# A chunked recurrent scan that runs into a gated MLP: another order for the sync engine's transfers, and for the seam between the two

**Profile.** One profiled execution on the slowest core, in us unless ns is written; L12 is line 12 of the kernel. 1 busy time (PEld: TensorE's weight loads), 2 busy tenths in 40 slices (PEclk: granted clock), 3 DMA queues, 4 the chain that ended last, 5 costly groups with the idle time before them and its releaser, 6 DMA issues.

```text
span 2339.4 us, 52543 instructions
## 1 busy us (share of the span) xinstructions
PE 2192.0 (94%) x22030; PEld 1987.3 (85%) x22030; DVE 748.6 (32%) x1172; ACT 446.7 (19%) x705; POOL 492.0 (21%) x695
## 2 busy tenths in 40 slices
PE   2788888878999999999999999999999999999999
PEld 1777787867888888899999999999999999999998
DVE  7364644331222222532222222222222222222222
ACT  0121212122222222211111111111111111111111
POOL 5343533234222223230300300300300300300000
PEclk9999988988999999999999999999999999999999
DMA  3555544322000000010100100100100100100000
GB/s 81 100 106 99 103 91 99 71 57 57 14 14 13 22 0 22 29 50 0 50 0 0 50 0 0 50 0 0 49 0 0 49 0 0 40 0 0 11 22 34
DMA packets 216079, 81.09 MB, mean 35 GB/s; under 512 B 180736, under 2 KB 200192, under 8 KB 215936
## 3 DMA queue, kind: packets, MB, share of 16 engines
q1 hardware_dynamic: 160016, 71.10, 12.9%
q10 hardware_dynamic: 55920, 7.87, 2.2%
HBM read 66.34 MB, written 12.58 MB: 34 GB/s over the span
## 4 chain that ended last, share of the span: by engine, by line
PE 78%; SPq 7%; POOL 7%; DMA 3%; issue 3%; DVE 1%; ACT 0%; ACTq 0%; DVEq 0%; POOLq 0%
PE pair L1818 41%; PE pair L1830 34%; POOL tt L736 3%; POOL tt_tmp L731 3%; PE pair L1505 2%; SPq L446 2%; SPq L475 1%; SPq L484 1%; SPq L506 1%; DMA l_in<-l_scratch 1%; DMA l_scratch<-lm 1%; DMA z_scratch<-zz 1%; SPq L435 0%; SPq L464 0%; POOL zz L739 0%
## 5 line engine op out<-in xcount | busy, mean ns | idle before, releaser
L1830 PE MATMUL pair<-e_dn,h_hi 128*128 128x320 f32 x3072 | 680.1, 308 | 0.0
L1818 PE MATMUL pair<-x_hi,e_up 128*128 (+1 forms) x1920 | 625.4, 391 | 0.0
L1373 DVE SCALAR_TENSOR_TENSOR h_lo<-pair,h_hi 128x512 fp32r<-128x512 f32 x384 | 265.5, 691 | 958.7 <-ACT h_hi L999 958.4
L1830 PEld LDWEIGHTS pair<-e_dn,h_hi 128*128 128x128 f32 x3072 | 529.1, 188 | 30.0 <-issue 0.5
L1830 PE MATMUL pair<-e_dn,h_lo 128*128 128x320 f32 x1536 | 474.6, 309 | 0.0
L1818 PE MATMUL pair<-x_lo,e_up 128*128 (+1 forms) x1152 | 453.6, 394 | 0.0
L999 ACT ACTIVATE h_hi<-pair 128x512 fp32r<-128x512 f32 x384 | 230.0, 599 | 1146.3 <-PE pair L1818 1146.3
L1818 PEld LDWEIGHTS pair<-x_hi,e_up 128*128 128x128 f32 x1920 | 360.6, 188 | 66.0
L1830 PEld LDWEIGHTS pair<-e_dn,h_lo 128*128 128x128 f32 x1536 | 288.3, 188 | 0.0
L1818 PEld LDWEIGHTS pair<-x_lo,e_up 128*128 128x128 f32 x1152 | 216.2, 188 | 33.4
L695 POOL CAST e_up<-stage 128x512 fp32r<-128x512 f32 x48 | 29.4, 613 | 839.1 <-PE pair L1830 812.7
(11 more groups left out here) (165 smaller groups left out, 2043.8 us busy)
## 6 DMA issues: line engine op xcount, KB each, us to landing
stage<-in_moe_w_dram SPq DMA_DIRECT2D x96, 128.0 KB, 2.7
stage<-in_moe_w_dram SPq DMA_DIRECT2D x64, 160.0 KB, 2.9
w_ext<-in_w_T_dram SPq DMA_DIRECT2D x48, 80.0 KB
x_raw<-in_b_T_dram SPq DMA_DIRECT2D x24, 160.0 KB
x_raw<-in_k_T_dram SPq DMA_DIRECT2D x24, 160.0 KB
a_raw<-in_a_T_dram SPq DMA_DIRECT2D x24, 160.0 KB
w_chk<-in_w_dram SPq DMA_DIRECT2D x16, 240.0 KB, 6.5
uv_s<-in_v_dram ACTq DMA_DIRECT2D x24, 160.0 KB, 4.4
```

Source lines behind the costliest of these rows:

```text
L1373: dve.scalar_tensor_tensor(out=h_lo[:, fc % 2, :], in0=h_bank[fc % 4][:, :], scalar=0.0, in1=h_hi[:, fc % 2, :].bitcast(F32), op0=ALU.max, ...
L1818: last = pe.matmul(bank[:, :], weights[:, wt, cols], x[:, xt, at], start=(i == 0), stop=(i == len(parts) - 1))
L1830: last = pe.matmul(acc_bank[j][:, 0:DM], h[:, fc % 2, cols], weights[:, part, fc, :], start=(fc == 0 and i == 0), stop=(fc == chunks - 1 a ...
```

**Old kernel.**

- median of 3 runs: 2334.48 us (2334.14 to 2341.46)
- the profiled execution, its time: 2341.1 us
- its span: 2339.4 us
- mean granted TensorE clock: 0.978
- PE busy: 2192.0 us (94%)
- DVE, ACT, POOL busy: 748.6, 446.7, 492.0 us

**Reference program.**

```python
def attn(r, k, v, w, a, b):                  # 4 batches, 8 heads, 768 steps, 40 wide
    state = zeros(B, H, 40, 40)
    for t in range(768):
        y[:, :, t] = r_t @ state
        Sa = state @ a_t
        state = state * w_t - outer(Sa, b_t) + outer(v_t, k_t)

x = attn(...) as 3072 x 320
xn = x / sqrt(mean(x * x) + 1e-6) * rms_g
x2 = (silu(xn @ w_gate) * (xn @ w_val)) @ w_out          # 320 -> 1536 -> 320
P = exp(x2 @ w_gate8 - max); 8 rounds of row and column normalising
out = sum over 8 experts of P[:, e] * (relu(x2 @ w1[e]) @ w2[e])   # 320 -> 1024 -> 320
```

**Change tried.** In SyncE's loop the order of the transfers becomes: y of the chunk before, store of T and Z, loads of a and x, store of L, fetch of T, fetch of L, fetches of Z, load of w, the check of w. Before, it was: store of T and Z, x, check, T, the first Z, y, L out and in, the other Z, a, w. VectorE scales x in two halves, one on either side of `close_t32`, and `x_ready` counts halves. GpSimd splits an early weight piece ahead of the solve instead of behind it. At the seam, VectorE makes the diagonal matrices ahead of the last `mask_ruv` pair and normalises between its halves; TensorE spreads ahead of the second `make_ruv`; the MLP's first product goes to the banks that y does not hold, and the wait for y moves to the second product; the splits of two pieces move from ahead of the MLP's first `h_lo` to behind it.

```diff
@@ -252,7 +252,7 @@
 
         pairs = [ctx.enter_context(nc.psum_tensor(f"pair{i}", [P, 1024], F32)) for i in range(4)]
         acc_bank = [pairs[i // 2][:, 512 * (i % 2):512 * (i % 2) + 512] for i in range(4)]
-        h_bank = [pairs[2 + i // 2][:, 512 * (i % 2):512 * (i % 2) + 512] for i in range(4)]
+        h_bank = [pairs[3 - i // 2][:, 512 * (i % 2):512 * (i % 2) + 512] for i in range(4)]
         p_lm, p_w, p_u, p_t = pairs
 
         pe_lm, pe_bk, pe_w, pe_u, pe_ut, pe_ds, pe_st, pe_ruv, pe_y, pe_m, pe_t32, pe_z32, pe_m2, pe_z12 = (
@@ -427,7 +427,7 @@
                       .then_inc(done, 16)
 
             def load_x(n):
-                wait_pos(sp, x_ready, n)
+                wait_pos(sp, x_ready, 2 * n)
                 go()
                 for half in range(2):
                     for slot in range(2):
@@ -533,7 +533,7 @@
 
             def load_front(blk):
                 if blk == 0:
-                    sp.wait_ge(x_ready, NC)
+                    sp.wait_ge(x_ready, 2 * NC)
                     go()
                     sp.wait_ge(a_ready, NC)
                     go()
@@ -563,29 +563,30 @@
             sp.wait_ge(pool_set, NSET_POOL)
             go()
             for i in range(-3, NC):
+                if valid(i - 1):
+                    put_y(i - 1)
                 if valid(i + 1):
                     put_tz(i + 1)
                 if i > -3 and valid(i + 3):
+                    load_a(i + 3)
                     load_x(i + 3)
+                if valid(i + 2):
+                    put_l(i + 2)
+                if valid(i + 1):
+                    get_t(i + 1)
+                if valid(i + 2):
+                    get_l(i + 2)
+                if valid(i + 1):
+                    get_zd(i + 1)
+                if i == BT // C + 1:
+                    load_front(0)
+                if valid(i + 1):
+                    get_zf(i + 1)
+                if valid(i + 4):
+                    load_w(i + 4)
                 if i > -3 and 2 * (i + 3) + 1 < NCHK:
                     load_check(2 * (i + 3))
                     load_check(2 * (i + 3) + 1)
-                if valid(i + 1):
-                    get_t(i + 1)
-                    get_zd(i + 1)
-                if i == BT // C + 1:
-                    load_front(0)
-                if valid(i - 1):
-                    put_y(i - 1)
-                if valid(i + 2):
-                    put_l(i + 2)
-                    get_l(i + 2)
-                if valid(i + 1):
-                    get_zf(i + 1)
-                if i > -3 and valid(i + 3):
-                    load_a(i + 3)
-                if valid(i + 4):
-                    load_w(i + 4)
                 if 0 <= i < EARLY + 2:
                     load_piece(i)
             for n in range(EARLY + 2, IN_SCAN):
@@ -740,6 +741,9 @@
                 pool.wait_ge(solve_step, base + SOLVE)
 
             for i in range(-2, NC):
+                if valid(i - 1) and i - 1 < EARLY:
+                    pool.wait_ge(lm_masked, min(2 * (i + 3), 2 * NC))
+                    split_first(i - 1)
                 if valid(i + 2):
                     solve(i + 2)
                 if i == -2:
@@ -754,8 +758,6 @@
                     pool.tensor_tensor(wr[REST:P, 2, 0, :], wr_in[REST:P, 2, :], wr[REST:P, 2, 0, :].bitcast(F32),
                                        ALU.subtract).then_inc(wr_split, 1)
                     pool.wait_ge(wr_split, 5)
-                if 0 <= i < EARLY:
-                    split_first(i)
 
             def rms(blk):
 
@@ -782,8 +784,8 @@
                         pool.wait_ge(hi_done, u + 1)
                         pool.tensor_tensor(h_lo[:, i % 2, :], prod[:, i % 2, :], h_hi[:, i % 2, :].bitcast(F32),
                                            ALU.subtract).then_inc(lo_done, 1)
-                        if isinstance(blk, int) and blk == 0 and IN_SCAN + 2 + i < NPIECE1:
-                            split_first(IN_SCAN + 2 + i)
+                        if isinstance(blk, int) and blk == 0 and IN_SCAN + i < NPIECE1:
+                            split_first(IN_SCAN + i)
                         if last_blk and i >= FC1 // 2:
                             pool.wait_ge(bank_full, 2 * W_FIRST)
                             if i == FC1 // 2:
@@ -803,8 +805,6 @@
             pool.tensor_tensor(rinv[:, :], msq[:, :], minus_half[:, :], ALU.pow).then_inc(again_rinv, 1)
             pool.wait_ge(pe_y, NC)
             pool.sem_inc(pool_begun, 1)
-            for n in range(IN_SCAN, IN_SCAN + 2):
-                split_first(n)
             blocks(pool, mlp_lo)
 
             def split_expert(par, e):
@@ -1051,7 +1051,7 @@
             def decay_after(n):
 
                 dve.wait_ge(in_w, 64 * (n + 1))
-                wait_pos(dve, x_ready, n)
+                wait_pos(dve, x_ready, 2 * n)
                 dve.tensor_tensor_scan(q_ex[:, ::-1], w_ext1[:, 1:HH * C1 + 1][:, ::-1], resets[:, ::-1], 0.0,
                                        ALU.mult, ALU.add).then_inc(q_ready, 1)
 
@@ -1082,14 +1082,13 @@
                 dve.tensor_tensor(split_steps(a_t[n % 3][:, :, :]), a_raw[:, :, :, :],
                                   split_steps(by_head(p_ex[n % 4])[:, :, 0:C]), ALU.mult).then_inc(a_ready, 1)
 
-            def scale_x(n):
-                dve.wait_ge(in_x, 64 * (n + 1))
-                dve.wait_ge(q_ready, n + 1)
-                wait_pos(dve, pe_bk, 2 * n)
-                for slot in range(2):
-                    last = dve.tensor_tensor(split_steps(x_bk[:, :, slot, :]), x_raw[:, slot],
-                                             split_steps(by_head(q_ex)[:, :, 1:C1]), ALU.mult)
-                last.then_inc(x_ready, 1)
+            def scale_x(n, slot):
+                if slot == 0:
+                    dve.wait_ge(in_x, 64 * (n + 1))
+                    dve.wait_ge(q_ready, n + 1)
+                    wait_pos(dve, pe_bk, 2 * n)
+                dve.tensor_tensor(split_steps(x_bk[:, :, slot, :]), x_raw[:, slot],
+                                  split_steps(by_head(q_ex)[:, :, 1:C1]), ALU.mult).then_inc(x_ready, 1)
 
             def masked(dst, pair):
                 return dve.tensor_tensor(dst, pair[:, :].rearrange("p (r h t) -> p r h t", r=2, t=C),
@@ -1219,14 +1218,16 @@
                     dve.wait_ge(bad_counted, 1)
                     dve.tensor_scalar(w_flag[0:1, 0:1], acc_bank[1][0:1, 0:1], 0.5, None, ALU.is_gt).then_inc(flag_ready, 1)
                     mean_square(0, acc_bank[0], 0)
+                    dve.wait_ge(rinv_ready, 1)
+                    diagonals(diag0, diag_ready)
                 if valid(i):
                     mask_ruv(i, 0)
+                if i == NC - 1:
+                    dve.wait_ge(g_in, 64)
+                    normalise(1, acc_bank[1], 0)
+                if valid(i):
                     mask_ruv(i, 1)
                 if i == NC - 1:
-                    dve.wait_ge(g_in, 64)
-                    dve.wait_ge(rinv_ready, 1)
-                    diagonals(diag0, diag_ready)
-                    normalise(1, acc_bank[1], 0)
                     dve.wait_ge(yc_stored[0], 64 * (NC // 2))
                     dve.sem_inc(chunk_seen, 1)
                     front_lo(0)
@@ -1236,11 +1237,15 @@
                     decay_before(i + 3)
                 if valid(i + 1):
                     mask_m(i + 1)
-                    close_t32(i + 1)
-                    close_z32(i + 1)
                 if valid(i + 3):
                     scale_a(i + 3)
-                    scale_x(i + 3)
+                    scale_x(i + 3, 0)
+                if valid(i + 1):
+                    close_t32(i + 1)
+                if valid(i + 3):
+                    scale_x(i + 3, 1)
+                if valid(i + 1):
+                    close_z32(i + 1)
                 if valid(i):
                     scale_y(i)
                 if 2 * (i + 3) + 1 < NCHK:
@@ -1550,7 +1555,7 @@
 
             def make_lm(n, part):
                 if part == 0:
-                    pe.wait_ge(x_ready, n + 1)
+                    pe.wait_ge(x_ready, 2 * n + 2)
                     pe.wait_ge(a_ready, n + 1)
                     wait_pos(pe, bk_copied, 2 * n)
                     wait_pos(pe, z32_done, n - 1)
@@ -1756,12 +1761,12 @@
                     make_ruv(i, 0)
                 if valid(i + 2):
                     turn_bk(i + 2, 1)
+                if i == NC - 1:
+                    spread(1, acc_bank[1], 0, diag0)
                 if valid(i):
                     make_ruv(i, 1)
                 if i >= 0 and valid(i + 1):
                     turn_g(i + 1)
-                if i == NC - 1:
-                    spread(1, acc_bank[1], 0, diag0)
                 if valid(i):
                     make_y(i, 0)
                     make_y(i, 1)
@@ -1842,6 +1847,8 @@
                 pe.wait_ge(pair_free, q - 1)
                 if i == 0:
                     pe.wait_ge(xn_lo, blk + 1)
+                if isinstance(blk, int) and blk == 0 and i == 1:
```

(3 more changed lines are left out.)

**Estimate beforehand.** The prediction took a ring through SyncE and GpSimd to bound the scan, with TensorE close behind. The scan's 23 us and the seam's 12 us made 35 us less, 2299 us, in a range of 2286 to 2316.

**Effect.** New time over old: 0.9883, so faster.

The changed kernel takes 2306.6 us (median of 5, 2304.08 to 2319.51), against 2334.48 us before (median of 5); the ratio is 0.9883 [0.9864, 0.9903]. The profiled execution after has a span of 2302.4 us, 37 us less than the profiled one before. That is 9 us more than the medians differ by: the executions of one kernel lie up to 16 us apart here, so the traces show where the time went, and the medians show how much.

What follows compares the result with a forecast made beforehand.

Steps and rivals of the forecast that it cites:

- the ring: In the scan before: waits through SyncE's issues and GpSimd's solve bound the kernel, a pass taking about 40 us.
- the scan's term: Scan: solves 38.5 us apart on average become passes of 36.4 us; 11 passes give back 2.1 us each, 23 us.
- its new limit: Scan after the change: T waits behind L's store, which waits for the mask; this ring makes a pass of 36.4 us.
- some 8 us sooner: GpSimd's solve in the scan: starts that much sooner with y sent during the solve and L's store ahead of T's fetch.
- The seam between scan and MLP: Between scan and MLP: waits for diagonals (3.42 us) and h_lo (7.09 us) go, with the product waiting for y: 12 us.
- the wait for y: At the seam: a product no longer waits for y, counted within the 12 us taken for the seam.
- T's landing: In the scan's new ring: after L's 4.69 and T's 3.43 us of issue, some 4 us of landing.
- The stretch from the products with T to the closing mask: In the scan's new ring: 26.9 us, or 24.3 us without the wait for x.
- The way to slower: Scan: T lands 6 us after its last issue, issues stretch 3 us; pass about 41 us, kernel about 2350; slower's chance 0.04.

**Why the prediction was right in its range and wrong in its parts.**

The forecast was 2299 us, in a range of 2286 to 2316. It came to 2306.6 us, so 28 us were saved where 35 were forecast. The gain has two causes: waits of TensorE at the seam that were taken away, the larger one by the medians (15 to 24 us with that part alone), and y's stores taken out of the ring, a closed chain of waits, that paced the scan (6 to 14 us with the scan's part alone). That the total fell in the range is partly luck: the scan's term was too large, and its new limit was not the one named.

**What paced the scan before.** The forecast said: a ring from GpSimd's solve through SyncE's issues back to the solve, lengthened by y's stores. That was right. Moving y's four transfers ahead of the wait for the solve, and nothing else, took the kernel to 2323.0 us from 2336.3 us (a ratio of 0.9957 [0.9932, 0.9983], the same as with the scan's whole part), and the start of TensorE's last u product of the scan from 500.8 to 479.3 us. The solve was forecast to start some 8 us sooner with the whole change; in the pass near 200 us the gap from one solve's end to the next one's start went from 23.0 to 15.2 us.

**The seam between scan and MLP.** The forecast said 12 us, from the waits for the diagonals (3.42 us), for h_lo behind two splits (7.09 us) and for y. TensorE's idle time between the last u and the MLP's first down product fell by 11.9 us, from 17.6 to 5.7, so the waits were sized right in sum. Singly, the wait for y was 3.0 us where the forecast left 1.5 us for it, and new waits of 1.8 and 1.1 us, for a mask and for the normalised block, took back as much. The term left out the clock: that stretch ran at a mean granted clock of 0.79 before and 1.00 after, which shortened the same 386 products from 23.8 to 19.3 us. With the seam's part alone the kernel took 2314.3 us against 2336.3 us, a ratio of 0.9916 [0.9896, 0.9937]. By the medians, with 15 to 24 us for the seam alone and 6 to 14 us for the scan alone, this is the larger part of the gain and the main cause of it: waits of TensorE at the seam that were taken away. The stretch itself took 40.9 to 41.5 us in three traces with the old seam and 25.0 to 27.5 us in five with the new one. That is 13 to 17 us, or about half of the 28.

**The scan.** The forecast said 23 us: 11 passes of 36.4 us instead of 38.5. This is the term that was mis-sized. The passes by TensorE's own u products (11 between the first and the last) took 37.8 us before and 36.0 us after, 19.4 us in all in the traces; with the scan's part alone the kernel took 2323.0 us, a ratio of 0.9957 [0.9938, 0.9975], 6 to 14 us where 23 were forecast. The 38.5 us had been read from the starts of the solves. The first solve started 47.8 us ahead of the first u, the last one 39.9 us ahead of the last u, so their spacing overstated TensorE's pass by 0.7 us, 8 us in all. Of the 19.4 us in the traces, 4.9 are busy time of TensorE: the same products took 348.0 us at a mean granted clock of 0.90 before and 343.1 us at 0.92 after.

**What the new pass is bound by.** The forecast named a ring through the closing mask of L, L's store, T's fetch and T's landing, and gave it 36.4 us. The changed kernel's passes take 36.0 us, which looks like a hit and is not one. A fetch of T landed a median 4.3 us after its issue before and 2.0 us after, and TensorE no longer waited for it. It waited for r instead: 16.5 us in 6 waits of up to 3.5 us, and 4.5 us ahead of the same product in one more pass, where the profile names no releaser. The load of r wasn't touched by the change and was not in the sum. ScalarE issues it behind its copy of u. In the pass near 200 us SyncE's loads of x were issued 4.7 us after it before, and a's long after; now both go out within about 2 us ahead of it, 960 KB. Its two issues stretched from 1.41 to 5.88 us, and it landed 9.5 us after the end of the first. The Trainium skill, "DMA: Bandwidth & Descriptors", section "Issuing engines are not separate DMA queues", says that transfers started by different engines run on the same DMA engines and interleave. By that rule a load on ScalarE's queue is held up by one on SyncE's, and the traces agree: the issues took 1.48 us with a and x moved behind, 5.88 us with them ahead.

**Where the rest of the expected gain went.** It was turned into the wait for r. With r loaded as soon as its tile was free, the changed kernel took 2293.8 us, 0.9834 [0.9799, 0.9868] of the kernel before instead of 0.9883 [0.9864, 0.9903], and its last u started at 465.5 us instead of 481.4. Only then did the wait for T appear that the forecast had made the limit (3.85 us in one pass, 17.2 us in all), and at 34.6 us a pass, not 36.4. One term of that ring was too long: T's landing, for which the forecast took some 4 us. In five passes of that run the product with T began 1.7 to 3.6 us after T's last issue ended. The stretch from the products with T to the closing mask, forecast at 24.3 us, was 20.5 us in one pass and 26.5 us in the next, so how the difference splits isn't pinned down. And the mere order of the other transfers brought nothing that could be resolved: with the seam's part, y early and r early, but L behind T and a last as before, the kernel took 2299.7 us, 0.9833 [0.9804, 0.9862].

**The way to slower.** The forecast said that T landing 6 us after its last issue, with 3 us more for the issues, would make a pass of 41 us. It landed sooner than before, not later (2.0 us after its issue, by the median, where it had been 4.3). L's eight stores now lie between it and the loads of x, and the check's loads are behind it. With the loads of a and x moved behind T's fetch as well it was 2.1 us, so at this distance they no longer mattered; which of the two moves did it was not tried singly.

What stays open: the seam's part gained about 20 us by medians and 15 us in its trace, the scan's part about 10 us by medians and 17 us in its trace. Executions of one kernel differ by 8 to 16 us, and these runs don't settle the split closer than that. An estimate from the lengths of the seam's stretch leaves 11 to 15 us of the 28 for the scan.

**What to carry to other kernels.**

When an engine off the critical path is freed, list every transfer that is issued close to the moved ones on any queue, also those that the change doesn't touch: here the next wait was for one of them, not for one that had been moved. Take the pace of a loop from marks on the engine that ends last, the same product in the first and the last pass, and not from the engine whose idle time caught the eye. And before a whole order is rearranged, try its single moves: here one moved call brought as much as the scan's whole new order (both 0.9957).

**What the runs showed of the hardware.**

Two 160 KB loads on ScalarE's queue took 1.4 us to issue when no bulk load had just gone out on SyncE's queue, and 4.0 to 5.9 us when six loads of the same size had been issued there in the 2 to 4 us before. ScalarE's next instruction, the copy of u_t, waits for the issues to end: in the pass near 200 us they ended at 204.78 us and the copy began at 204.88 us, 2.1 us after the transposes that feed it had begun, where in the kernel before it began 1.1 us after them. The same small fetches of T landed a median 4.3 us after their issue right behind 1.1 MB of loads of x and of the check, and 2.0 us with L's small stores in between and the check's loads behind.
